# Reordering VectorE's and ScalarE's work where one layer pair ends and the next begins, and one weight sum in the last product

**Trace summary.** One profiled execution on the slowest core, in us unless ns is written; L12 is line 12 of the kernel. 1 busy time (PEld: TensorE's weight loads), 2 busy tenths in 40 slices (PEclk: granted clock), 3 DMA queues, 4 the chain that ended last, 5 costly groups with the idle time before them and its releaser, 6 DMA issues. The chain is left out here.

```text
span 586.4 us, 8605 instructions
## 1 busy us (share of the span) xinstructions
PE 560.9 (96%) x2908; PEld 502.9 (86%) x2908; DVE 463.6 (79%) x707; ACT 354.0 (60%) x606; POOL 283.9 (48%) x297
## 2 busy tenths in 40 slices
PE   7898989999999999999999999989999998999997
PEld 5666769888988999999999999969999997899997
DVE  5788888877776323699898989789999868999881
ACT  6998888889997355655554454355445445554440
POOL 6779998898985676554000000687657530000000
PEclk9999989989999999999999999999999999999999
DMA  6364533545433233333743533022111335446241
GB/s 172 89 186 101 137 95 96 174 123 135 116 82 72 78 107 109 108 107 108 269 135 109 182 90 105 1 88 75 54 55 57 96 91 167 156 135 215 82 157 59
DMA packets 34172, 67.07 MB, mean 114 GB/s; under 512 B 6864, under 2 KB 18768, under 8 KB 34128
## 3 DMA queue, kind: packets, MB, share of 16 engines
q1 hardware_dynamic: 33984, 66.28, 38.0%
q10 hardware_dynamic: 144, 0.23, 0.1%
HBM read 63.70 MB, written 2.80 MB: 113 GB/s over the span
## 5 line engine op out<-in xcount | busy, mean ns | idle before, releaser
L564 POOL TENSOR_TENSOR w_lo<-w_raw,w_hi 128x768 fp32r<-128x768 f32 (+1 forms) x62 | 105.5, 1704 | 52.5 <-ACT w_hi L628 51.9
L564 POOL TENSOR_TENSOR w_lo<-s_sum,w_hi 128x384 fp32r<-128x384 f32 x32 | 37.7, 1191 | 119.1 <-ACT w_hi L628 119.1
L628 ACT ACTIVATE w_hi<-s_sum 128x768 fp32r<-128x768 f32 (+1 forms) x64 | 43.4, 684 | 78.4 <-DVE s_sum L880 52.0
L628 ACT ACTIVATE w_hi<-w_raw 128x768 fp32r<-128x768 f32 (+1 forms) x77 | 56.5, 736 | 31.0 <-PE o_ps L1120 15.7
L608 ACT ACTIVATE soft<-soft,neg_max 112x448 f32<-112x448 f32 x96 | 63.0, 661 | 2.7 <-DVE soft L762 2.7
L762 DVE TENSOR_SCALAR_CACHE_REDUCE soft<-soft,neg_abs 112x448 f32<-112x448 f32 x96 | 60.6, 668 | 2.3 <-ACT soft L598 2.0
L769 DVE TENSOR_TENSOR p_lo<-probs_t,p_hi 112x896 fp32r<-112x896 f32 x37 | 40.3, 1089 | 21.9 <-ACT p_hi L617 21.7
L1118 PE MATMUL mlp_ps<-x_hi,w_hi 128*128 128x448 f32 x132 | 49.7, 376 | 0.0
L1120 PE MATMUL mlp_ps<-x_hi,w_lo 128*128 128x448 f32 x132 | 48.7, 369 | 0.0
L1119 PE MATMUL mlp_ps<-x_lo,w_hi 128*128 128x448 f32 x132 | 48.7, 369 | 0.0
L598 ACT ACTIVATE soft<-scores 112x896 f32<-112x896 f32 x47 | 43.0, 914 | 7.4 <-PE scores L1081 7.4
(11 more groups left out here) (236 smaller groups left out, 1753.1 us busy)
## 6 DMA issues: line engine op xcount, KB each, us to landing
w_raw<-w_units SPq DMA_DIRECT2D x120, 384.0 KB, 3.2
q_raw<-qT SPq DMA_DIRECT2D x24, 224.0 KB, 3.0
k_raw<-kT SPq DMA_DIRECT2D x23, 224.0 KB, 2.7
v_raw<-v_rows SPq DMA_DIRECT2D x24, 112.0 KB, 2.8
inv_all<-inv_rows SPq DMA_DIRECT2D x24, 112.0 KB, 3.1
y_t<-y_out SPq DMA_DIRECT2D x12, 224.0 KB, 2.8
inv_rows<-row_inv SPq DMA_DIRECT2D x24, 1.8 KB, 3.0
k_raw<-kT ACTq DMA_DIRECT2D x1, 224.0 KB, 3.3
```

Source lines behind the costliest of these rows:

```text
L564: pool.tensor_tensor(w_part(w_lo, n), w_source(n), f32(w_part(w_hi, n)), ALU.subtract).then_inc(w_lo_pool, 1)
L628: nc.scalar.activation(w_part(w_hi, n), w_source(n), ACT.Copy).then_inc(w_hi_done, 1)
```

**Starting point.**

| what | value |
|---|---|
| time, median of 3 | 584.13 us (584.12 to 587.4) |
| the profiled execution, its own time | 588.14 us |
| its span | 586.4 us |
| TensorE (PE) busy | 560.9 us, 96% |
| VectorE (DVE) busy | 463.6 us, 79% |
| ScalarE (ACT) busy | 354.0 us, 60% |
| GpSimd (POOL) busy | 283.9 us, 48% |
| granted TensorE clock, 340 to 390 us | 1.00 |
| TensorE busy, 340 to 382 us | 42.00 of 42 us |
| TensorE busy, 382 to 390 us | 6.25 of 8 us |

**Computes.**

```python
scores = cap * np.tanh(scale * (q @ k.T) / cap)
attn = exp(scores - max) / sum
x = attn @ v                                  # 896 tokens x 768
h = x @ moe_w_in                              # 768 x 2048
g = np.where(h > 0.0, h, np.exp(np.minimum(h, 0.0)) - 1.0)
x = g @ moe_w_out                             # 2048 x 768
h = x @ moe2_w_in
g = np.maximum(0.01 * h, h)
out = g @ moe2_w_out
```

**Patch.** Three places. Block 1's four weight sums on VectorE, which stood together behind `add_to(0, "p4", ...)`, are spread: two ahead of `x_low("p1")`, one behind each of the next two `x_sum`. The split of the fourth operand's input (`x_high("p2")` on ScalarE, `x_low("p2")` on VectorE) moves: on ScalarE from before block 1's weights to after `block_keep(0)`, on VectorE ahead of block 0's additions; the sum y21 - y11, the input of p4, goes behind both `block_hidden` of block 0. In the last product (`l == 1`), at item 4, the weight sum of item 5 goes from before `second_sum`, `weight_low` and `g_low` of item 4 to behind them.

```diff
@@ ScalarE
             x_high("p6")
-            x_high("p2")
             w_high(GEMM1 + 6)
             w_high(GEMM1 + 7)
             for q in range(GEMM1 + 1, GEMM2[1]):
@@
                 if p == "p1" and i != 1:
                     block_keep(i)
+                if i == 0 and p == "p1":
+                    x_high("p2")
                 if i == 0 and p == "p6":
                     leak(0, "p3")
@@ VectorE, second(l)
-                    if n + 1 < FULL2 and GEMM2[l] + n + 1 in SUM_ITEMS:
+
+                    late = l == 1 and n == PQ
+                    if n + 1 < FULL2 and GEMM2[l] + n + 1 in SUM_ITEMS and not late:
                         weight_sum(GEMM2[l] + n + 1)
                     if PQ <= n < 2 * PQ and (l or n - PQ >= PRE):
                         second_sum(l, n - PQ)
@@
                         weight_low(GEMM2[l] + n)
                     g_low(l, n)
+                    if late:
+                        weight_sum(GEMM2[l] + n + 1)
@@ VectorE, border
             for p in SUMS:
                 weight_sum(GEMM1 + BLOCK_AT[0, p])
+
+            weight_sum(GEMM1 + BLOCK_AT[1, "p5"])
+            weight_sum(GEMM1 + BLOCK_AT[1, "p6"])
             x_low("p1")
             dve.wait_ge(xc_split, X_GROUPS.index("p1") + 1)
             x_sum(y12, y12, y11, ALU.subtract)
+            weight_sum(GEMM1 + BLOCK_AT[1, "p3"])
             x_low("p5")
             x_sum(y11, y22, y11, ALU.add)
+            weight_sum(GEMM1 + BLOCK_AT[1, "p7"])
             x_low("p6")
             dve.wait_ge(u3_done, HC)
             add_to(0, "p4", y21, kept_u2[0], y21_done)
-            for p in SUMS:
-                weight_sum(GEMM1 + BLOCK_AT[1, p])
             for q in range(GEMM1 + 1, GEMM2[1] + 1):
 
                 i, p = BLOCK_SEQ[q - GEMM1 - 1]
+                if i == 0 and p == "p6":
+                    x_low("p2")
                 if p == "p6":
                     block_add(i, "p6")
                 if i == 0 and p == "p6":
                     block_add(0, "p3")
-                    x_low("p2")
+                    block_add(0, "p7")
                     block_hidden(0, "p3")
-                    block_add(0, "p7")
+                    block_hidden(0, "p7")
                     dve.wait_ge(xc_split, X_GROUPS.index("p2") + 1)
                     x_sum(y21, y21, y11, ALU.subtract)
-                    block_hidden(0, "p7")
```

**After the run.** The edit hardly moved the run time (-0.28%).

The changed kernel takes 585.11 us (median of 20 runs, 581.83 to 587.07); the kernel before, run beside it, 585.7 us (20 runs, 583.9 to 588.87). The ratio is 0.9972, 95% interval 0.9959 to 0.9986: faster by 0.28%, some 1.6 us. The means of the same runs are 586.18 and 584.67 us, 1.5 us apart; the medians lie only 0.6 us apart. Two later comparisons of the same program gave 0.9966 (0.994 to 0.9991) and 0.9967 (0.9942 to 0.9991). Over all runs whose granted clock is on record, the runs at 1.00 average 584.58 us before (14 runs) and 583.07 us after (12), those at 0.994 average 587.49 us (33) and 585.47 us (16).

The account below looks back on a forecast made before the run. The prediction took the kernel as bound by TensorE, busy for 96% of the span. Savings of 2.8 us at the border and 1.6 us in the last product make 4.4 us off 584.1, so 579.7 us, range 578.2 to 583.5 us.

Parts of the forecast that it names:

- TensorE's waits are what can be had, about 5.3 us in all: After 360 us: TensorE's waits on work the change reorders, plus some 0.2 us per restart, make about 5.3 us.
- The late weight sum takes away the wait at item 4, 1.6 us: Last product: with the weight sum later, the 1.4 us wait on an activation remainder goes, 1.6 us with its restart.
- The border returns 2.8 us: Blocks 0 to 1: quarters near 388 and 389 us, weight wait gone, 0.5 to 0.8 us left before p3; saves 2.8 us.
- The rest of the time stays as it is: Outside the border and the last product: no term in the sum, only 2.8 and 1.6 us come off 584.1 us.
- The strongest way to the other side: Border: added sums stretch the splits feeding p6 and y21, TensorE waits there and for p4; 586.5 us, no own chance given.
- The base of 584.13 us: Whole kernel before the change: the starting time, written as 584.1 us, from which the forecast took 4.4 us.

Follow-up runs that it names:

- one restart fewer: Changed kernel with the last product's item 2 activation remainder ahead of block 7's last differences, its high part ahead of the last leak: 0.9985 (0.996 to 1.0011).
- forced restarts: Changed kernel with 42 TensorE waits added in blocks 2 to 7, in two kernels with short and long waits changed over: 619.18 and 616.88 us.

**Why the forecast missed.**

Forecast was 4.4 us less, 579.7 us, from 584.13. Measured is 1.6 us less, ratio 0.9972, at 585.11 us.

The main cause of the outcome is that less waiting of TensorE was removed than forecast, 3.5 us in place of 4.4, and that TensorE's own pace, which the forecast took as fixed, gave back 2.0 us of it in the changed kernel's trace. From its restart at 482.83 us to the end it started a matmul every 206.7 ns, where the trace before has 202.7 ns: 466 steps of 4.0 ns are 1.9 us. Net is 1.5 us from the first block matmul to the end, which is what the timed runs show; how much of it is the pace's on average stays open (below). Against the forecast saving of 4.4 us that trace shows 1.4 us less from the border, 0.5 us more from the last product, and 2.0 us lost to the pace.

- *TensorE's waits are what can be had, about 5.3 us in all.* The size is right: the four waits that the change aimed at (on a weight remainder of GpSimd, twice on block 0's finished quarters, and at item 4) cost 5.33 us in the trace before, restarts included. No kernel here won more than 3.2 us of it: with the border, the late sum and one restart fewer, and no long slow stretch, the part behind the first block matmul took 207.24 us against 210.41 us.
- *The late weight sum takes away the wait at item 4, 1.6 us.* Right in mechanism, and a little more than forecast: the wait is gone, and with the late sum alone 1.7 us are saved in the trace, ratio 0.9972 (0.9945 to 0.9998). In the changed kernel's trace, where the pace was slow, the short stalls behind item 4 are gone too, and the last product lost 2.1 us less in waits.
- *The border returns 2.8 us.* The mis-sized term: TensorE's loss in the blocks fell from 3.70 to 2.34 us, by 1.4 us. With the border's part alone the kernel took 0.9994 (0.9973 to 1.0014) of the time before. The forecast left about 0.9 us, all of it in front of block 1's p3. Three things were in its place. The wait in front of p3 cost 1.36 us, as TensorE stood ready 1.10 us ahead of the first finished quarter; by the clock of the trace before, that quarter was done at 388.9 us and not near 388 (the second at 389.6 and not at 389). The split, moved ahead of block 0's additions, first waited 1.40 us for ScalarE's high part of its own input, then took 2.23 us, so the additions began 0.48 us later than before, and the addition for p7, now ahead of p3's end, held the first quarter up by a further 0.5 us. The forecast had VectorE waiting in that place anyway. Second, a new wait in front of block 0's p6 cost 0.44 us, its restart included: the chain of splits that makes its input slipped by 0.47 us, as the remainder for p1, behind the moved sums, took 2.25 in place of 1.77 us. Third, a new wait in front of block 0's p4 cost 0.52 us: the input for p4 did move earlier, but by 0.35 us only, and TensorE came to it 1.7 us sooner. The starts and durations on VectorE named here repeat within 0.03 us in all eight traces with the changed border, and the wait at p3 is there in each, 1.08 to 1.24 us long; but no run takes the parts of the border change one by one.
- *The rest of the time stays as it is.* Wrong, and not foreseen: TensorE has two paces, and which one a long stretch gets differs between executions of the same program. Two more traces of the changed kernel had the slow pace over 439 matmuls in the blocks and over 376 in the last product; a second trace of the kernel before had it over 376, the first over none.
- *The strongest way to the other side*, sums that stretch the chain to p6, so that TensorE waits there and again for p4, did happen in kind, at 0.44 and 0.52 us. The other savings outweighed it, and 586.5 us, which is 2.4 us above the kernel before, was not reached.
- *The base of 584.13 us* was low: 20 runs put the kernel before at 585.7 us. Without that the forecast would have been 581.3 us, still below the measured 585.11. It has its share in the miss, as 1.6 us less than 584.13 would be 582.5 us; but the saving was forecast at 4.4 us and came out at 1.6 whatever the base.

The page "SBUF — State Buffer" of the Trainium skill, section "Who interferes with whom", says that a VectorE instruction with two inputs in SBUF contends with a GpSimd instruction that reads SBUF, as it takes its second input through the shared interface. The traces agree: a sum of 128x384 took 0.55 us at 361.08 us with GpSimd idle, and 1.37 us at 369.75 us with GpSimd at work. An addition of 128x448 with one input in PSUM took 0.60 to 0.63 us throughout. The rows of the changed kernel:

```profile
361.08 0.55 DVE L881 TENSOR_TENSOR s_sum<-w_raw 128x384 f32<-128x384 f32 x1
...
363.65 2.48 POOL L564 TENSOR_TENSOR w_lo<-s_sum,w_hi 128x384 fp32r<-128x384 f32 x2 [90.83 <-ACT w_hi L628]
366.08 2.33 POOL L564 TENSOR_TENSOR w_lo<-w_raw,w_hi 128x384 fp32r<-128x384 f32 x1
368.37 2.34 POOL L564 TENSOR_TENSOR w_lo<-s_sum,w_hi 128x384 fp32r<-128x384 f32 x1
371.68 1.98 POOL L564 TENSOR_TENSOR w_lo<-s_sum,w_hi 128x384 fp32r<-128x384 f32 x1 [0.97 <-ACT w_hi L628]
```

These rows also show which of VectorE's instructions were stretched: those that started with one of GpSimd's under way. The remainder of 128x1344 at 365.29 us did and took 2.25 us; the same operation at 371.22 us took 1.56 us, though GpSimd started 0.46 us behind it.

What stays open. How much of the saved waiting the pace takes away on average is not settled. Three traces of the changed kernel have 500, 439 and 410 slow steps from the border on, two of the kernel before none and 392, on average 450 and 196; if that is the true difference, 254 steps of 4.0 ns cost the change 1.0 us on average. The same traces lose 2.84, 3.14 and 3.23 us in waits after and 6.31 and 5.80 us before, 3.0 us less on average, and 3.0 less 1.0 is 2.0 us, near the 1.6 to 2.0 us of the timed comparisons. Five traces do not establish it. Adding two self-waits of TensorE, which lengthened its waits by 0.45 us in the trace, gave 0.9954 (0.9929 to 0.9979) beside 0.9967 (0.9942 to 0.9991) without them: the direction fits, the intervals overlap. What decides between the two paces was not found.

**What to carry to other kernels.**

Before idle time of VectorE is filled, price the work at its duration beside a busy GpSimd, and look at the neighbours too: a sum that takes 0.56 us alone took 1.37 us and just fitted a gap of 1.39 us, but the remainder behind the first moved sums grew from 1.77 to 2.25 us. Work that is put ahead of what another engine waits for must have its input ready: the moved split cost not only its 2.23 us but 1.40 us of waiting ahead of it. Where one engine sets the time, compare its pace, start to start over some hundred instructions, and not only its waits: a busy share of 100% hid 2% here. A gain of a few microseconds in one trace is not yet one; take several traces of the same program first.

**What the hardware showed that was not expected.**

TensorE, matmuls of 128x448 each with its own weights, granted clock 1.00, 20.00 of 20 us busy in both cases:

```profile
420.00:440.00 20.00, 20.00 (x98) 1.00 0.22 62
520.00:540.00 20.00, 20.00 (x99) 1.00 0.50 165
```

These are two stretches of the second trace of the changed kernel (stretch, its us, TensorE busy and instructions, granted clock, DMA share, GB/s). The first ran at 206.7 ns a matmul, the second at 202.7 ns; neither the clock nor the busy time tells them apart. Nor does the DMA traffic: in the first trace of the changed kernel the stretch from 520 to 540 us ran at 206.7 ns, with the same operations and nearly the same traffic as the second row above:

```profile
520.00:540.00 20.00, 20.00 (x99) 1.00 0.50 172
```

Within a fast stretch the single steps come round in a pattern of five (199, 207, 202, 203, 202 ns), within a slow one each is 206 or 207 ns. Stretches of over 60 steps had one of these two figures, within 0.1 ns, and nothing between. They changed only where TensorE had paused for something, down to pauses too small for the wait view: in the second trace of the kernel before it began behind a start that was 0.08 us late. At the three restarts of the changed border, in eight traces with it, the slow pace followed 10 times in 24; at the three of the old border, in three traces, once in nine; behind forced restarts twice in 80.

The page "TensorE: Matmul & The Clock Gate" of the Trainium skill, section "Wait — 56ns, not 53.3ns?", puts the spacing of back-to-back warm matmuls at N ÷ 2.4 GHz and about 2.5 ns, which for 448 columns is 189.2 ns, an estimate from that page. The traces, with a weight load for each matmul, show 202.7 or 206.7 ns, and they decide.
